# Attention and two expert layers: another order of clears and loads on the way into the experts, fewer idle transposes, logits by column groups

## What was changed

The clears ahead of a layer's first load are those of experts 0 and 1 in both layers, and the six others are issued by SyncE and ScalarE around and behind that load, whose address is now a constant. TensorE's idle transposes there go from 28 to 12 in the first and from 72 to 54 in the second way in, where it also no longer waits for the tables. The third W1 is issued ahead of the first tile's loop, not behind it. The logits of a tile are computed in four column groups: each of the four 128-row slices of the weights (padded to 32 columns) is held in its own 32 columns of the array and the tile's x streams past, giving 4 x 32 partial rows; ScalarE copies them out, and one matmul with the constant `fold` adds the four. The last head's sums are those of every other head.

```diff
@@ -127,7 +127,9 @@
         onesb = sb("onesb", [PN, PN], bf16)
         trib = sb("trib", [PN, PN], bf16)
         trif = at("trif", M_H0, [PN, PN])
-        wr = sb("wr", [PN, DC, 2 * E])
+        WG = PN // DC
+        wr = sb("wr", [PN, DC, WG])
+        fold = sb("fold", [PN, 2 * E])
 
         W1S, W2S = 3, 2
         W1 = [at(f"W1_{u}", o, [PN, DC, F]) for u, o in enumerate((M_W1, M_K, M_X))]
@@ -251,7 +253,6 @@
         HEAD_NORM = 5
         ACCS = KT - 1
         EVEN = (KT - 1) // 2
-        DIRECT = [0] * (NH - 1) + [2]
 
         def wait(eng, s, val):
 
@@ -309,6 +310,7 @@
         scat = [sem(f"scat{m}") for m in range(2)]
         t1_done, t1_out = sem("t1_done"), sem("t1_out")
         tl_done, tl_out = sem("tl_done"), sem("tl_out")
+        lp_done, lp_out = sem("lp_done"), sem("lp_out")
         t_exp, t_osel, t_negmax = sem("t_exp"), sem("t_osel"), sem("t_negmax")
         t_R, t_rank, t_pos = sem("t_R"), sem("t_rank"), sem("t_pos")
         t_chain = sem("t_chain")
@@ -321,8 +323,8 @@
             for e in experts:
                 c = eng.value_load(cnt_i[m][0:1, e:e + 1], min_val=0, max_val=N)
                 eng.dma_start(xs[ds(c + (m * E + e) * RS, PN), :],
-                              padrow[:, :]).then_inc(pad_first[m] if e < FIRST_PADS[m] else pads[m], 16)
-        FIRST_PADS = (2, 1)
+                              padrow[:, :]).then_inc(pad_first[m] if e < FIRST_PADS else pads[m], 16)
+        FIRST_PADS = 2
         NTC = 10
         WCH = 4
         SPLIT_IN = [3, 4, 5, 6]
@@ -385,10 +387,7 @@
                     load_v(h + 1)
 
             for m in range(2):
-                pad_regions(sp, m, range(2) if m == 0 else (0, *range(E // 2 + 2, E)))
-                sp.wait_ge(tables[m], 1)
-                tiles = sp.value_load(tend_i[m][0:1, E - 1:E], min_val=E, max_val=MAXT)
-                first = sp.value_load(row_i[m][0:1, 0:1], min_val=0, max_val=NR * RS - PN)
+                pad_regions(sp, m, range(FIRST_PADS))
 
                 def load_x(i, slot):
                     row = sp.value_load(row_i[m][0:1, ds(i, 1)], min_val=0, max_val=NR * RS - PN)
@@ -399,15 +398,17 @@
                         sp.wait_ge(rt_scat[u], 16 * TB * (B // 2))
                 else:
                     sp.wait_ge(ob_free, 1)
-                sp.wait_ge(pad_first[m], 16 * FIRST_PADS[m])
-                sp.dma_start(xring[:, 0:ROW], xs[ds(first, PN), :]).then_inc(x_in[m], 16)
-                if m == 0:
-                    pad_regions(sp, m, range(4, 6))
-                    sp.wait_ge(x_in[m], 16)
-                    load_x(1, 1)
-                    pad_regions(sp, m, range(6, E))
-                sp.wait_ge(pads[m], 16 * (E - FIRST_PADS[m]))
-                for n in range(2 if m == 0 else 1, XR):
+                sp.wait_ge(pad_first[m], 16 * FIRST_PADS)
+                first = m * E * RS
+                sp.dma_start(xring[:, 0:ROW], xs[first:first + PN, :]).then_inc(x_in[m], 16)
+                pad_regions(sp, m, range(4, 6))
+                sp.wait_ge(tables[m], 1)
+                tiles = sp.value_load(tend_i[m][0:1, E - 1:E], min_val=E, max_val=MAXT)
+                sp.wait_ge(x_in[m], 16)
+                load_x(1, 1)
+                pad_regions(sp, m, range(6, E))
+                sp.wait_ge(pads[m], 16 * (E - FIRST_PADS))
+                for n in range(2, XR):
                     sp.wait_ge(x_in[m], 16 * n)
                     load_x(n, n)
                 sp.wait_ge(xt_done[m], 1)
@@ -444,7 +445,7 @@
                 if not has(g):
                     return
                 u = g % 2
-                for t in range(1, KT - DIRECT[g]):
+                for t in range(1, KT):
                     pool.wait_ge(exp_done, KT * g + t + 1)
                     if t == 1:
                         wait(pool, sum_done, g - 1)
@@ -602,16 +603,13 @@
 
             def sums(g):
 
-                pe.wait_ge(acc_step, ACCS * (g + 1) - DIRECT[g])
+                pe.wait_ge(acc_step, ACCS * (g + 1))
                 if has(g + 3):
                     pe.wait_ge(qht_out, 2 * (g + 3) + 2)
                 wait(pe, norm, HEAD_NORM * (g - 1) + 4)
-                parts = [Acc[g % 2], *(P[g % 2][:, t, :] for t in range(KT - DIRECT[g], KT))]
-                for n, part in enumerate(parts):
-                    for r in range(SG):
-                        last = nc.tensor.matmul(PS[32 * r:32 * r + 32, TR, 0:SW], ones[:, 0:32],
-                                                part[:, r * SW:(r + 1) * SW],
-                                                start=(n == 0), stop=(n == len(parts) - 1))
+                for r in range(SG):
+                    last = nc.tensor.matmul(PS[32 * r:32 * r + 32, TR, 0:SW], ones[:, 0:32],
+                                            Acc[g % 2][:, r * SW:(r + 1) * SW], start=True, stop=True)
                 last.then_inc(sum_done, 1)
 
             def back_values(g):
@@ -727,7 +725,7 @@
             pe.wait_ge(wr_in, 32)
             pe.wait_ge(rt_acc, B)
             nc.tensor.matmul(PS[0:1, 5, 0:NR], onesb[:, 0:1], Raccb[:, :], start=True, stop=True).then_inc(cnt_mm, 1)
-            keep_busy(28, TR)
+            keep_busy(12, TR)
             for t in range(TB):
                 pe.wait_ge(handed, t + 1)
                 keep_busy(9, TR)
@@ -760,6 +758,14 @@
                     if f % 4 == 3:
                         last.then_inc(h_done[m], 1)
 
+            def logit_parts(i):
+
+                pe.wait_ge(t1_out, i + 1)
+                for d in range(DC):
+                    last = nc.tensor.matmul(PS[d * WG:(d + 1) * WG, X1B, 0:PN], wr[:, d, :], x1T[:, d, :],
+                                            start=True, stop=True)
+                last.then_inc(lp_done, 1)
+
             def down(m, i, s, part):
 
                 if part == 0:
@@ -769,6 +775,8 @@
                 for f in chunks:
                     nc.tensor.matmul(PS[:, YB, 0:DM], hTh[:, f, :], W2H[s][:, f, :], start=(f == 0), stop=False)
                     nc.tensor.matmul(PS[:, YB, 0:DM], hTh[:, f, :], W2L[s][:, f, :], start=False, stop=False)
+                if m == 0 and part == 0:
+                    logit_parts(i)
                 pe.wait_ge(h_lo[m], i * 2 + (part + 1))
                 for f in chunks:
                     last = nc.tensor.matmul(PS[:, YB, 0:DM], hTl[:, f, :], W2H[s][:, f, :],
@@ -784,11 +792,9 @@
                 last.then_inc(t1_done, 1)
 
             def logits(i):
-                pe.wait_ge(t1_out, i + 1)
-                for d in range(DC):
-                    last = nc.tensor.matmul(PS[:, LB, 0:2 * E], x1T[:, d, :], wr[:, d, :],
-                                            start=(d == 0), stop=(d == DC - 1))
-                last.then_inc(tl_done, 1)
+                pe.wait_ge(lp_out, i + 1)
+                nc.tensor.matmul(PS[:, LB, 0:2 * E], x1T[:, 0, :], fold[:, :],
+                                 start=True, stop=True).then_inc(tl_done, 1)
 
             def ranks(i):
                 pe.wait_ge(t_R, i + 1)
@@ -819,6 +825,8 @@
                 if m == 0:
                     trans_x1(start)
                     keep_busy(4, TR)
+                    logit_parts(start)
+                    keep_busy(4, TR)
                     logits(start)
                     keep_busy(10, TR)
                     ranks(start)
@@ -826,10 +834,8 @@
                     pe.wait_ge(rt_acc, start + (B + 1))
                     nc.tensor.matmul(PS[0:1, LB, 0:NR], onesb[:, 0:1], Raccb[:, :], start=True, stop=True).then_inc(cnt_mm, 1)
                     keep_busy(30, TR)
-                    pe.wait_ge(tables[1], 1)
-                    keep_busy(12, TR)
                     pe.wait_ge(ob_free, 1)
-                    keep_busy(30, TR)
+                    keep_busy(24, TR)
 
 
         @block.scalar
@@ -945,6 +951,8 @@
             def route_acts(i):
                 act.wait_ge(t1_done, i + 1)
                 nc.scalar.copy(x1T, PS[:, X1B, 0:DM].rearrange("p (c n) -> p c n", c=DC)).then_inc(t1_out, 1)
+                act.wait_ge(lp_done, i + 1)
+                nc.scalar.copy(x1T[:, 0, :], PS[:, X1B, 0:PN]).then_inc(lp_out, 1)
                 act.wait_ge(t_negmax, i + 1)
                 nc.scalar.activation(tex[:, :], PS[:, LB, 0:E], ACT.Exp, bias=tneg[:, 0:1],
                                      accum_out=tden[:, 0:1]).then_inc(t_exp, 1)
@@ -955,12 +963,15 @@
                 if m == 0:
                     for u in range(2):
                         act.wait_ge(rt_scat[u], 16 * TB * (B // 2))
-                pad_regions(act, m, range(2, 4) if m == 0 else range(1, E // 2 + 2))
+                else:
+                    act.wait_ge(ob_free, 1)
+                pad_regions(act, m, range(2, 4))
                 act.wait_ge(tables[m], 1)
                 act.wait_ge(xt_done[m], 1)
                 nc.scalar.copy(xT, PS[:, XTB, 0:DM].rearrange("p (c n) -> p c n", c=DC)).then_inc(xt_out[m], 1)
                 if m == 0:
```

(7 more changed lines are left out.)

## The computation

```python
# attention: q pooled in pairs along the sequence, B=4, H=8, S=1152, D=64
q_pool = q.reshape(B, H, S // 2, 2, D).mean(axis=3)
attn = softmax(q_pool @ k.T / sqrt(D)); x = attn @ v          # -> [2304, 512]
# first expert layer: E=8, F=1024
do = x @ w_skip > 0                        # only these rows are computed
e_idx = argmax(x @ w_gate); gate_w = softmax(x @ w_gate)[e_idx]
out = x; out[do] = x + gate_w * (relu(x @ w1[e]) @ w2[e])     # e = e_idx of the row
# second expert layer, all rows
logits = x @ w_gate;  e_idx = argmax(logits);  gate_w = softmax(logits)[e_idx]
eom = sigmoid(x @ w_output_gate)
out = gate_w * eom[e_idx] * (relu(x @ w1[e]) @ w2[e])
```

## Where the time went without the edit

| what | before |
|---|---|
| median of three runs | 1132.31 us (1131.96 to 1133.72) |
| the profiled execution | 1136.18 us, span 1134.4 us |
| TensorE busy | 1100.0 us, 97% |
| VectorE, ScalarE, GpSimd busy | 742.0, 532.1, 459.0 us |
| chain that ended last | TensorE 93%, VectorE 2%, DMA 1% |
| mean DMA rate | 117 GB/s |

### Its profile

The page is one execution under the profiler, slowest core; times in us unless marked ns, Lnnn a source line. Parts: engine busy times, 40 slices in busy tenths (PEclk is TensorE's granted clock), DMA queues, the critical chain, the costliest instruction groups (busy, mean ns, idle before and its releaser), DMA issues.

```text
span 1134.4 us, 22186 instructions
## 1 busy us (share of the span) xinstructions
PE 1100.0 (97%) x7849; PEld 924.7 (82%) x7849; DVE 742.0 (65%) x1706; ACT 532.1 (47%) x945; POOL 459.0 (40%) x337
## 2 busy tenths in 40 slices
PE   7999999999999999999799999999899999999996
PEld 6777777777777777777588999999789999999995
DVE  7667667787778777786336777776455655556641
ACT  3566655555655565664224444444153444353420
POOL 0678877777876788777610000000001101101100
PEclk9899999999999999999899999999899999999999
DMA  5262235223323233211559114356484281241100
GB/s 130 63 222 70 72 80 148 64 75 87 89 80 80 76 78 102 74 42 33 197 160 385 41 37 177 121 222 242 154 336 146 98 328 43 61 154 37 46 10 15
DMA packets 74398, 132.61 MB, mean 117 GB/s; under 512 B 11040, under 2 KB 29472, under 8 KB 74320
## 3 DMA queue, kind: packets, MB, share of 16 engines
q1 hardware_dynamic: 43568, 50.84, 16.8%
q10 hardware_dynamic: 26096, 68.96, 16.7%
q0 software_dynamic: 4656, 11.79, 3.0%
HBM read 106.12 MB, written 19.24 MB: 111 GB/s over the span
## 4 chain that ended last, share of the span: by engine, by line
PE 93%; DVE 2%; ACTq 1%; DMA 1%; issue 1%; ACT 0%; POOL 0%; DVEq 0%; SPq 0%; POOLq 0%
PE PS L757 23%; PE PS L597 14%; PE PS L514 11%; PE PS L566 9%; PE PS L576 8%; PE PS L581 7%; PE PS L770 6%; PE PS L774 6%; PE PS L771 6%; PE PS L612 1%; PE PS L635 1%; PE PS L789 1%; DVE mx L1062 1%; DMA moe<-xs 1%; ACTq L838 0%
## 5 line engine op out<-in xcount | busy, mean ns | idle before, releaser
L454 POOL TENSOR_TENSOR arena_a<-arena_a,arena_p 128x576 f32<-128x576 f32 x222 | 330.3, 1488 | 88.6 <-ACT arena_p L875 66.4
L1062 DVE TENSOR_REDUCE mx<-PS 128x1 f32<-128x384 f32 (+1 forms) x480 | 246.7, 551 | 111.3 <-PE PS L566 107.6
L757 PE MATMUL PS<-moe,W 128*128 128x128 f32 x2432 | 279.0, 275 | 1.5 <-ACT moe L961 1.5
L757 PEld LDWEIGHTS PS<-moe,W 128*128 128x128 f32 x2432 | 276.2, 192 | 3.7 <-ACT moe L961 1.9
L875 ACT ACTIVATE arena_p<-PS 128x576 f32<-128x576 f32 x288 | 187.7, 653 | 137.5 <-PE PS L581 135.5
L576 PE MATMUL PS<-QHT,KA 128*128 128x288 f32 x576 | 188.1, 331 | 0.0
L1167 DVE TENSOR_TENSOR W2L<-W2R,W2H 128x1024 fp32r<-128x1024 f32 x144 | 169.7, 1220 | 17.4 <-ACT W2H L847 16.8
L566 PE MATMUL PS<-KA,QHT 128*128 128x384 f32 (+1 forms) x480 | 176.4, 369 | 2.1 <-DVE mx L1062 2.0
L581 PE MATMUL PS<-QLT,KB 65*128 65x288 f32 x576 | 172.0, 302 | 0.3 <-ACT QLT L886 0.3
L847 ACT CAST W2H<-W2R 128x1024 fp32r<-128x1024 f32 x148 | 144.3, 1048 | 50.9 <-PE PS L774 42.3
L597 PE MATMUL PS<-arena_p,arena_a 128*64 128x288 f32 x1152 | 160.5, 414 | 0.0
(11 more groups left out here) (181 smaller groups left out, 1157.6 us busy)
## 6 DMA issues: line engine op xcount, KB each, us to landing
W<-in_moe_w ACTq DMA_DIRECT2D x16, 2048.0 KB, 14.9
W2R<-in_moe_w ACTq DMA_DIRECT2D x16, 2048.0 KB
moe<-xs SPq DMA_DIRECT2D x40, 258.0 KB, 2.7
arena_a<-in_k SPq DMA_DIRECT2D x32, 288.0 KB, 3.0
arena_a<-in_v SPq DMA_DIRECT2D x32, 288.0 KB, 2.8
KB<-KA SPq DMA_DIRECT2D x32, 288.0 KB, 3.1
arena_a<-in_q SPq DMA_DIRECT2D x32, 256.0 KB, 3.2
xs<-padrow SPq DMA_DIRECT2D x9, 258.0 KB, 3.7
```

Source lines behind the costliest of these rows:

```text
L454: nc.gpsimd.tensor_tensor(Acc[u], Acc[u], P[u][:, t, :], ALU.add).then_inc(acc_step, 1)
L757: last = nc.tensor.matmul(PS[:, HB + f // 4, (f % 4) * PN:(f % 4 + 1) * PN], W1[s][:, d, f * PN:(f + 1) * PN], xT[:, d, :], start=(d == 0) ...
L1062: vec.reduce_max(mx3[0:n, t, c:c + 1], PS[0:n, MXB + b % 2, 0:KB_], AX.X).then_inc(pr_max, 1)
```

## Expected

TensorE was taken to bound the kernel, with 93% of the span. The terms summed to about -7.5 us; with the change's finer contention unknown, the forecast was 1125.5 us, range 1121.5 to 1129.5.

## On the chip

The kernel needs nearly the same time, 0.25% less.

The changed kernel takes 1129.89 us (median of 20 runs, 1128.03 to 1133.53) against 1132.15 us before (20 runs, 1130.58 to 1137.23): ratio 0.9975, 95% interval 0.9967 to 0.9983. It is 2.3 to 2.8 us faster; 6.8 were forecast.

A forecast was written before the change was run, and what follows sets the result against it.

The forecast's parts named there:

- early W1 load: First layer's first tile: third W1's issue holds ScalarE's queue 4.51 us behind it; issuing it ahead of the tile gives -2.1 us.
- First way in: Ahead of the first layer's tiles: x's transposes wait behind idle ones; 16 fewer let them start sooner, -2.0 us.
- Last sums: End of attention: 6 of 18 matmuls kept, about 0.8 us instead of 2.42, but GpSimd adds two more; net about -0.6 us.
- Logits: In 15 tiles: column groups about 0.4 us and fold 0.2 replace 0.81; -0.2 us each, -3 in all.
- +0.5 at the end: Last, exposed tile: the new logits add a copy and four idle transposes, +0.5 us.
- Second way in: Ahead of the second layer: x some 0.8 us sooner behind two clears at a fixed address, next tile's x earlier too; together -1.3 us.
- cold start: Second way in: 18 fewer transposes idle TensorE over 2 us; the lower clock, at even odds, costs 2 us: +1.
- The claim that the second x would come earlier too: Second way in: the next tile's x also comes earlier; part of the joint -1.3 us, not sized separately.

## Afterwards

### Why the gain was a third of the forecast

**Main cause: the early W1 load stands in front of the second tile's x.** Moving the third W1 ahead of the first tile was to give 2.1 us by freeing ScalarE's queue behind that tile, and the second tile did fall from 16.73 to 14.44 us. But in the changed kernel its 2 MB were issued 1.7 us ahead of the 258 KB of the second x, which took 7.7 us to land, and the first tile grew from 14.60 to 16.69 us. With W1 late again the changed kernel took 1130.15 us, within the noise of its 1129.89; with W1 behind the second x 1127.94 us, and the first tile 14.51; and in the kernel before, where W1 and that x were issued 0.01 us apart, x first, the early W1 alone gave 1128.53 us, ratio 0.9964. Two parts of the change turned the order: with 12 idle transposes and not 28, W1 was issued 0.9 us behind the copy of the first x instead of 1.6, and SyncE, which now reads the tables between its two loads, issued the second x 2.6 us behind it instead of 1.6. How much each of the two did was not tested apart. The step that failed is the one which priced the load without asking what it would be issued in front of once the rest of the change was in: of its 2.1 us nothing was left.

**First way in: forecast -2.0 us, in fact about -1.0 in the traces.** The delay of the transposes was read from one execution, itself 3.9 us above the median of its kernel (1136.18 against 1132.31). There the transposes started 2.19 us behind the landing of x. In another execution of the same old way in they started 0.87 us behind it, and the stretch from the last exponential took 28.38 us, not 30.90. In 6 us from about 15.3 us behind the last exponential TensorE got through 37 idle transposes at a granted clock of 0.64 in the first, and through 48 at 0.84 in the second. From ScalarE's copy behind the last sums to the first up product, the two profiled executions with the old way in took 24.6 and 23.4 us, and the six with the new one 22.4 to 23.3, 23.0 on average. With only the two ways in changed the kernel took 1131.93 against 1131.99 us (ratio 0.9982 to 1.0009), which resolves none of it. The mechanism was right; the size of the term hung on the clock of one execution.

**Last sums: forecast -0.6, in fact +0.6 against ordinary executions.** The prediction took 2.42 us for the 18 matmuls from the chain of that same execution; their own records there end 1.3 us earlier, and what held ScalarE's copy for the rest stays open. Elsewhere the same 18 took 1.14 us in the chain. In all five profiled kernels with the short sums ScalarE's copy started 5.55 to 5.57 us behind the last exponential, with the old sums at 4.99 in the two others and at 6.27 in the kernel before. GpSimd's two further additions cost more than the matmuls that they replace.

**Logits: forecast -0.2 a tile and +0.5 at the end, in fact -0.1 and about -0.6.** The column groups overlap as forecast (0.35 us) and the fold is cheap (0.13), but the down product between them takes 1.12 us in place of 0.92, which the forecast put at nothing, so a tile step gains 0.1 us. With the logits put back the 12 tiles between the second and the last took 174.96 instead of 173.81 us, and the kernel 1131.51. The Trainium skill says in "TensorEngine Tiling (Array Packing)", section "Theoretical Speedup", that 32-wide tiles give up to four times; here eight passes of 128 columns took 0.35 us in four groups and 0.87 us as full-width transposes, 2.5 times. The exposed last tile, from the end of its rows' combine to the counts, took 6.7 us instead of 7.3. At a granted clock of 0.50 the old logits there took 1.89 us, the groups 0.66 and the fold 0.45; that the shorter work at the low clock is the reason was not tested apart.

**Second way in: forecast -1.3, with +1 for a cold start, in fact nothing that the traces show.** The first x came 1.8 us sooner after the counts, more than forecast. No cold start showed: the granted clock was 1.00 by the first tile in spite of 1.87 us idle. But the second x was issued behind the weight loads and came only 0.2 us sooner after the counts, and the first tile took 15.73 us against 14.14. The claim that the second x would come earlier too is the step that failed. Where it is issued ahead of the weights, that tile takes 13.19 us. The old way in had the same risk: its x was issued 0.7 us behind the first weight load in the execution with 14.14 us, and 0.08 us ahead of it in one with 13.19. From the last tile of the first layer to the end of that tile the two executions with the old way in took 49.61 and 49.31 us, and two with the new way in and the old logits 48.78 and 50.09.

Added up from the traces: logits about -1.8, first way in about -1.0, second 0, sums +0.6, the first two tiles -0.2, together -2.4 us, beside the measured -2.3 (medians) and -2.8 (ratio). What is left open is why the early W1 alone gained 3.9 us when its tile steps account for 2.2; the late issue cost 2.1, 2.1 and 6.2 us in three traces, so its mean may well be above the first one, but that was not measured.

### What to carry to other kernels

A load moved forward has to be priced by what it is issued in front of: find the small transfer that is needed next, and let the large one go right behind it, in an order that the program fixes. When a wait is shortened, list the issues whose order it had kept; here fewer idle transposes and a later read of the tables let ScalarE's weight load overtake SyncE's x. Before a term of two microseconds is taken from a single trace, compare that execution's time with the median of the runs: the one used here lay 0.3% above it and had stretches that others had not.

### What the runs showed of the hardware

- The order of two issues decides. 258 KB issued 0.01 us ahead of 2 MB from another queue landed in 3.1 us, and 1.7 us behind them they took 7.7 us; the median of all 40 such loads was 2.7. The Trainium skill, "DMA: Bandwidth & Descriptors", section "Queues, rings and completion order", says that the DMA engines take turns between queues packet by packet; the trace agrees in so far as x landed at 584.1 us, ahead of the W1 load, which was issued 1.7 us before it at 574.6 us and took 10.9 us.
- On one queue a small transfer fared worse: a clear of 258 KB issued on SyncE's queue behind 4 MB landed 16.8 us later.
- The third of three 2 MB loads issued in a row held ScalarE's queue for 4.51, 4.62 and 5.98 us, while the first two took 0.40 each.
- After 1.72 us of idle TensorE in a tile the granted clock stayed at 1.00, and after 3.19 us it was 0.50 in the next 3.2 us; that tile took 4 us more than its like.
- Attention is nearly the same program in all eight profiled kernels, yet four had the low clock at 30 to 35 us (granted 0.50 or 0.66), and their attention ended at 548.6 to 549.7 us against 547.2 to 548.1 in the others. No part of the change goes with it.
